# First loads reordered, small tables in one transfer with their own semaphores, first query multiply behind the mask's doubling

## What was changed

The gate weights `wg`, padded with zeros on the host, join the identity in `cst`. The small per-token tables, the modality ids and the modality bias join one array `tbl` with its own semaphore; `half` and `row` share another, `s_row`. The first gate logits wait for `cst` alone, and `prefix_sums` and `lanes` wait for `s_row`. The sync engine's list has a new order: query 4 goes ahead of the later masks, and masks, tables and loads 4 and 5 alternate. GpSimd's first query multiply waits for the end of the mask's doubling. ScalarE does three levels of the second powers group ahead of the first keys and four in step 1. The products of zeros go from 2 + 6 at the start and 4 in each of steps 0 and 1 to 2 + 8 at the start and 6 in step 0. The token biases move from step 3 to step 6.

```diff
@@ sync engine
             sp.dma_start(cst[:, :], cst_in).then_inc(s_cst, 16)
-            sp.wait_ge(s_wgz, 1)
-            sp.dma_start(wg[:, :, 0:E], w_gate.rearrange("(c p) e -> p c e", p=P)).then_inc(s_sml, 16)
             load_qk(3)
             load_kv(3)
+            load_qk(4)
             sp.wait_ge(s_pw, 29)
-            for h in range(4, H):
-                load_mask(h)
-            sp.dma_start(half[:, :], half_in).then_inc(s_cst, 16)
-            sp.dma_start(row[:, :], row_in).then_inc(s_cst, 16)
-            sp.dma_start(mod_raw[:, :, :], mod_id.rearrange("(t p) w -> p t w", p=P)).then_inc(s_mod, 16)
-            sp.dma_start(biases[:, :, :], mod_bias.rearrange("m e -> (m e)").partition_broadcast(P)
-                         .rearrange("p (m e) -> p m e", m=2)).then_inc(s_mod, 16)
-            for n in range(4, NH):
+            load_mask(4)
+            load_mask(5)
+            sp.dma_start(tbl[:, :], tbl_in).then_inc(s_tbl, 16)
+            load_kv(4)
+            load_qk(5)
+            load_kv(5)
+            load_mask(6)
+            load_mask(7)
+            sp.dma_start(half[:, :], half_in).then_inc(s_row, 16)
+            sp.dma_start(row[:, :], row_in).then_inc(s_row, 16)
+            for n in range(6, NH):
                 load_qk(n)
                 load_kv(n)
...
@@ GpSimd
-            pool.memset(wg[:, :, :], 0.0).then_inc(s_wgz, 1)
...
+                if n == 0:
+                    pool.wait_ge(s_dbl, 3 * 7 - 1)
                 pair = step_of(n)[1]
...
@@ ScalarE
-            def pair_powers(group):
-                for b in range(7):
+            def pair_powers(group, levels=range(7)):
+                for b in levels:
...
             pair_powers(0)
+            pair_powers(1, range(3))
             decayed_keys(0)
             for t in range(0, NH + 2):
                 if t == 1:
-                    pair_powers(1)
+                    pair_powers(1, range(3, 7))
...
@@ VectorE
-                if t == 3:
+                if t == 6:
                     token_biases()
...
@@ TensorE
             pe.wait_ge(s_zero, 1)
             keep_warm(2, BU)
-            keep_warm(6)
+            keep_warm(8)
...
                 if n == 0:
-                    pe.wait_ge(s_sml, 16)
-                    pe.wait_ge(s_cst, 48)
+                    pe.wait_ge(s_cst, 16)
...
             def prefix_sums(b):
+                if b == 0:
+                    pe.wait_ge(s_row, 32)
...
                     scores(t)
-                    if t < 2:
-                        keep_warm(4)
+                    if t == 0:
+                        keep_warm(6)
```

More of the change, by code:

```diff
@@ L17 @@
 C_ID = 0
[L18 to L22, removed]
+C_WG = P
+T_REV = 0
+T_TILE = T_REV + 8
+T_COUNT = T_TILE + 16
+T_TOK = T_COUNT + 16
+T_BIAS = T_TOK + 32
+T_MOD = T_BIAS + 16
 H_TRI, H_ONE, H_LANE = 0, P, 2 * P
@@ L31, in shape_constants @@
     n_slots = B * (-(-S // F_slot) + E - 1)
[L32 to L38, removed]
+    c = np.zeros((P, T_BIAS), np.float32)
+    c[:, T_REV:T_REV + E] = E - np.arange(E)
+    c[:, T_COUNT:T_COUNT + S // P] = 1 + np.arange(S // P)
+    c[:, T_TILE:T_TILE + S // P] = P * np.arange(S // P)
+    c[:, T_TOK:T_TOK + T // P] = P * np.arange(T // P)
+    c[:, T_TOK + T // P:T_TOK + 2 * (T // P)] = np.arange(P)[:, None]
     half = np.zeros((P, 3 * P), np.float32)
@@ L44, in shape_constants, with build @@
     row = np.concatenate([np.tril(np.ones((E, E))).reshape(-1), np.repeat(np.arange(n_slots), E)])
-    return {"cst": c, "half": half, "row": row.astype(np.float32).reshape(1, -1)}
-def build(nc, qk, kv, lam, mod_id, w_gate, mod_bias, w1, w2, w_in, w_out, cst_in, half_in, row_in, out):
+    return {"tbl": c, "half": half, "row": row.astype(np.float32).reshape(1, -1)}
+def build(nc, qk, kv, lam, w1, w2, w_in, w_out, cst_in, tbl_in, half_in, row_in, out):
     B, NPAIR, _, _, _, _ = qk.shape
@@ L84, in build @@
         ident = cst[:, C_ID:C_ID + P]
+        wg = cst[:, C_WG:C_WG + KC * 32].rearrange("p (c e) -> p c e", c=KC)
+        tbl = sb("tbl", [P, tbl_in.shape[1]])
+        biases = tbl[:, T_BIAS:T_BIAS + 2 * E].rearrange("p (m e) -> p m e", m=2)
+        mod_raw = tbl[:, T_MOD:T_MOD + 2 * NT].bitcast(I32).rearrange("p (t w) -> p t w", w=2)
         half = sb("half", [P, 3 * P], mybir.dt.int16)
@@ L89, in build @@
         row = sb("row", [1, row_in.shape[1]])
-        wg = sb("wg", [P, KC, 32])
         lgT = sb("lgT", [NCH * 32, 2, P])
-        mod_raw = sb("mod_raw", [P, NT, 2], I32)
         mod_bit = sb("mod_bit", [P, NT], I32)
@@ L95, in build @@
         mod_n = sb("mod_n", [P, NT])
-        biases = sb("biases", [P, 2, E])
         btok = sb("btok", [P, NT, E])
@@ L183, in build @@
         s_cst = sem("s_cst")
-        s_sml = sem("s_sml")
-        s_mod = sem("s_mod")
+        s_tbl = sem("s_tbl")
+        s_row = sem("s_row")
         s_lam = sem("s_lam")
@@ L208, in build @@
         s_lg = sem("s_lg")
-        s_wgz = sem("s_wgz")
         s_lt = sem("s_lt")
@@ L389, in token_parts @@
             def token_parts(b):
-                pool.wait_ge(s_cst, 48)
+                pool.wait_ge(s_tbl, 16)
                 pool.wait_ge(s_til, b + 1)
-                for z, column in enumerate((C_TOK, C_TOK + NT)):
+                for z, column in enumerate((T_TOK, T_TOK + NT)):
                     pool.tensor_tensor(id_parts[:, :, z, :], in_tile[:, :, :],
-                                       cst[:, column:column + NTB].unsqueeze(2).to_broadcast([P, NTB, NTB]), ALU.mult)\
+                                       tbl[:, column:column + NTB].unsqueeze(2).to_broadcast([P, NTB, NTB]), ALU.mult)\
                         .then_inc(s_idp, 1)
@@ L658, in token_biases @@
             def token_biases():
-                dve.wait_ge(s_cst, 48)
-                dve.wait_ge(s_mod, 32)
+                dve.wait_ge(s_cst, 16)
+                dve.wait_ge(s_tbl, 16)
                 link(dve.tensor_scalar(mod_bit[:, :], mod_raw[:, :, 0], 1, None, ALU.bitwise_and))
@@ L714, in expert_choice @@
                 link(dve.tensor_tensor(wgt[:, :, :], lg[:, :, :], mxb, ALU.is_equal))
-                rev = cst[:, C_REV:C_REV + E].unsqueeze(1).to_broadcast(shb)
+                rev = tbl[:, T_REV:T_REV + E].unsqueeze(1).to_broadcast(shb)
                 link(dve.tensor_tensor(wgt[:, :, :], wgt[:, :, :], rev, ALU.mult))
@@ L731, in positions @@
                 link(dve.tensor_tensor(in_tile[:, :, :], posf[:, :].unsqueeze(2).to_broadcast(sq),
-                                       cst[:, C_TILE:C_TILE + NTB].unsqueeze(1).to_broadcast(sq), ALU.is_ge))
+                                       tbl[:, T_TILE:T_TILE + NTB].unsqueeze(1).to_broadcast(sq), ALU.is_ge))
                 link(dve.tensor_reduce(tile1[:, :], in_tile[:, :, :], axis=AXX, op=ALU.add))
-                dve.tensor_tensor(in_tile[:, :, :], cst[:, C_COUNT:C_COUNT + NTB].unsqueeze(1).to_broadcast(sq),
+                dve.tensor_tensor(in_tile[:, :, :], tbl[:, T_COUNT:T_COUNT + NTB].unsqueeze(1).to_broadcast(sq),
                                   tile1[:, :].unsqueeze(2).to_broadcast(sq), ALU.is_equal).then_inc(s_til, 1)
@@ L738, in lanes @@
             def lanes(b):
+                if b == 0:
+                    dve.wait_ge(s_row, 32)
                 for z in range(2):
@@ L1221, in attention_layout @@
     return np.ascontiguousarray(qk), np.ascontiguousarray(kv)
-_NAMES = ["moe_modality_id", "moe_w_gate", "moe_modality_bias", "moe_w1", "moe_w2", "moe2_w_in", "moe2_w_out"]
+_NAMES = ["moe_w1", "moe_w2", "moe2_w_in", "moe2_w_out"]
 def kernel(**inputs):
@@ L1239 @@
     arrays |= {n: np.ascontiguousarray(inputs[n]) for n in _NAMES}
-    arrays["moe_modality_id"] = arrays["moe_modality_id"].view(np.int32).reshape(T, 2)
+    gate = np.zeros((P, D // P, 32), np.float32)
+    gate[:, :, 0:E] = np.asarray(inputs["moe_w_gate"]).reshape(D // P, P, E).transpose(1, 0, 2)
+    arrays["cst"] = np.concatenate([np.eye(P, dtype=np.float32), gate.reshape(P, -1)], axis=1)
     arrays |= shape_constants(B, S, H, E, SLOT_COLUMNS)
+    modality = np.ascontiguousarray(inputs["moe_modality_id"]).view(np.float32).reshape(T // P, P, 2)
+    arrays["tbl"] = np.concatenate([arrays["tbl"], np.tile(np.asarray(inputs["moe_modality_bias"]).reshape(1, -1), (P, 1)),
+                                    modality.transpose(1, 0, 2).reshape(P, -1)], axis=1)
     nc = bacc.Bacc("TRN2", target_bir_lowering=False, num_devices=1)
```

## The computation

```python
# attention, per 64-token block
intra = einsum('bhij,bhjd->bhid', einsum('bhic,bhjc->bhij', qb, kb) * Dmask, vb)
inter = einsum('bhic,bhce->bhie', qb * lam_pow, kv_state)
out   = intra + inter
kv_state = lam_block * kv_state + einsum('bhsd,bhse->bhde', kb * rev_pow, vb)
# mixture of experts, top 1
logits = x @ w_gate + modality_bias[modality_id]
e_idx  = argmax(logits, axis=1)
out[mask_e] = gate_w[mask_e, None] * (maximum(x[mask_e] @ w1[e], 0) @ w2[e])
# dense layer
h = x @ w_in
out = (h * clip(h + 3, 0, 6) / 6) @ w_out
```

## Where the time went without the edit

| | us |
|---|---|
| median of 3 runs | 503.25 (503.07 to 503.25) |
| profiled execution, own time | 500.86 |
| its span in the trace | 499.0 |
| PE busy in the span | 484.2 (97%) |
| VectorE, ScalarE, GpSimd busy | 249.4, 206.2, 51.4 |

### One profiled run, no edit

How to read it: one execution, slowest core, us unless ns; L and a number is a source line. 1 busy time by engine, 2 the same in 40 slices (tenths; PEclk the granted TensorE clock), 3 DMA queues, 4 the chain that set the end, 5 groups by cost and what they waited for, 6 DMA issues and landing times.

```text
span 499.0 us, 7949 instructions
## 1 busy us (share of the span) xinstructions
PE 484.2 (97%) x2973; PEld 417.6 (84%) x2976; DVE 249.4 (50%) x430; ACT 206.2 (41%) x340; POOL 51.4 (10%) x67
## 2 busy tenths in 40 slices
PE   7799999999999999999999999999999999999995
PEld 3587878998999999998888888888888888888883
DVE  6365966658544435436533444454334545543331
ACT  5345546225334425335433434443334444433331
POOL 2163360023000000000000000300000030000003
PEclk9999999999999999999999999999999999999999
DMA  7799879445343242422332222423322252310002
GB/s 226 125 328 302 268 245 353 171 143 155 122 137 110 86 169 85 149 103 85 123 128 88 84 85 84 170 96 123 117 88 84 84 169 84 107 63 3 0 0 85
DMA packets 48487, 65.19 MB, mean 131 GB/s; under 512 B 4802, under 2 KB 32579, under 8 KB 48451
## 3 DMA queue, kind: packets, MB, share of 16 engines
q1 hardware_dynamic: 39986, 54.87, 33.5%
q0 software_dynamic: 1920, 6.29, 3.7%
q10 hardware_dynamic: 6544, 3.54, 2.4%
HBM read 58.01 MB, written 6.29 MB: 129 GB/s over the span
## 4 chain that ended last, share of the span: by engine, by line
PE 89%; DVE 4%; DMA 2%; ACT 1%; SPq 1%; issue 1%; POOL 0%; ACTq 0%; DVEq 0%
PE ps L1103 13%; PE ps L1135 13%; PE ps L1105 13%; PE ps L1137 13%; PE ps L1104 13%; PE ps L1136 13%; PE ps L972 2%; PE ps L1073 2%; PE ps L1003 2%; PE ps L999 1%; PE ps L1064 1%; DMA w_raw<-in_moe_w 1%; PE ps L983 1%; PE ps L1017 1%; DMA row<-in_row 1%
## 5 line engine op out<-in xcount | busy, mean ns | idle before, releaser
L840 DVE TENSOR_TENSOR w_lo<-w_raw,w_hi 128x1024 fp32r<-128x1024 f32 x80 | 94.6, 1222 | 65.6 <-ACT w_hi L515 65.6
L1103 PE MATMUL ps<-x_hi,w_hi 128*128 128x512 f32 (+2 forms) x320 | 120.3, 376 | 1.9 <-DVE h_lo L870 1.1
L1105 PE MATMUL ps<-x_hi,w_lo 128*128 128x512 f32 (+2 forms) x320 | 119.2, 373 | 0.0
L1104 PE MATMUL ps<-x_lo,w_hi 128*128 128x512 f32 (+2 forms) x320 | 118.8, 371 | 0.0
L515 ACT ACTIVATE w_hi<-w_raw 128x1024 fp32r<-128x1024 f32 x80 | 80.5, 1052 | 53.1 <-PE ps L1137 50.9
L927 DVE SCALAR_TENSOR_TENSOR stage<-stage,ps 128x512 f32<-128x512 f32 x48 | 33.0, 687 | 101.2 <-ACT stage L605 100.2
L605 ACT ACTIVATE stage<-ps,half 128x512 f32<-128x512 f32 x48 | 33.1, 689 | 117.6 <-PE ps L1105 117.6
L1135 PE MATMUL ps<-w_hi,h_hi 128*128 128x512 f32 x192 | 75.9, 395 | 0.0
L1137 PE MATMUL ps<-w_hi,h_lo 128*128 128x512 f32 x192 | 75.4, 393 | 0.0
L1136 PE MATMUL ps<-w_lo,h_hi 128*128 128x512 f32 x192 | 74.7, 389 | 0.0
L1103 PEld LDWEIGHTS ps<-x_hi,w_hi 128*128 128x128 f32 x320 | 60.1, 188 | 10.5 <-issue 1.3
(11 more groups left out here) (141 smaller groups left out, 465.5 us busy)
## 6 DMA issues: line engine op xcount, KB each, us to landing
w_raw<-in_moe_w SPq DMA_DIRECT2D x32, 512.0 KB, 4.7
w_raw<-in_moe_w_in SPq DMA_DIRECT2D x24, 512.0 KB, 3.3
w_raw<-in_moe_w_out SPq DMA_DIRECT2D x24, 512.0 KB, 4.8
qk_in<-in_qk SPq DMA_DIRECT2D x16, 384.0 KB, 5.5
kv_in<-in_kv SPq DMA_DIRECT2D x15, 384.0 KB, 5.3
x_scratch<-stage ACTq DMA_DIRECT2D x16, 192.0 KB, 5.5
kv_in<-in_kv ACTq DMA_DIRECT2D x1, 384.0 KB, 3.9
mask<-powers SPq DMA_DIRECT2D x6, 64.0 KB, 4.6
```

Of the source, the lines that this page charges most:

```text
L840: dve.tensor_tensor(w_lo[p % 2][:, part, :], w_raw[p % 4][:, part, :], w_hi[p % 2][:, part, :].bitcast(F32), ALU.subtract).then_inc(s_wlo, 1)
L1103: pe.matmul(bank_out, sh_, mh_, start=(z == 0), stop=False)
L1104: pe.matmul(bank_out, sh_, ml_, start=False, stop=False)
L1105: ins = pe.matmul(bank_out, sl_, mh_, start=False, stop=(z == len(pairs) - 1))
```

## On the chip

The kernel now needs 1.5% less time.

The changed kernel took 493.96 us (median of 4 runs, 493.38 to 498.02) against 503.16 us for the kernel before (501.2 to 503.25, 4 runs). The ratio is 0.9853 (95% interval 0.9826 to 0.9879), so it is faster, and the time lies in the predicted range of 493.7 to 498.7 us, 0.26 us above its lower end.

A forecast was written before the change was run, and what follows sets the result against it. Attention steps 0 to 3 were taken to hold the gain, with TensorE alone setting the pace from step 4. Step 4 starting 8.3 us earlier, less 0.4 us for late transfers, gave 495.3 us, range 493.7 to 498.7.

The forecast's parts named there:

- The wait for the tables: First gate logits waiting for the small tables: removing this takes away 2.5 us of TensorE idling and the half clock after it.
- The doubling of the mask: Mask doubling on VectorE before step 0: without GpSimd's multiply beside it, 0.7 us off each of two levels, mask 1.5 us earlier.
- The longer warm-up: Start of attention: unbroken products of zeros bring the full clock sooner; step 0's scores ran 1.66 us, step 2's 0.94 us.
- The lead at step 4: Attention step 4 starts near 19.8 us instead of 28.1 us, 8.3 us saved, which should reach the end whole.
- the allowance: The 0.4 us of the saving that the prediction gave back for transfers that land late.
- the way to lose everything: In-order sync queue: stalls of 2.5 us plus 1.2 us half-clock work at three steps, 504.5 us; slower given 0.02.

## Afterwards

### Why the prediction was right, and where its sum was not

**The main cause.** The change is faster by 1.5% (ratio 0.9853, interval 0.9826 to 0.9879) because TensorE no longer stalls for microseconds early in attention. About half of the gain came from two parts of the change made together: the first gate logits stopped waiting for the last small table, and the query of step 4 was issued ahead of the tables. With the separate semaphores alone the kernel took 501.63 us against 501.96 us (ratio 0.9991, nothing); with the new load order added, 498.44 against 502.45 us (0.9924, interval 0.9896 to 0.9953). With the old load order put back into the whole change it took 499.06 against 502.45 us (0.9938, interval 0.9921 to 0.9956). The order is thus worth about 4.3 us when it is taken out of the whole change (0.0085 of 502 us), and 3.4 us when it is added to the separate semaphores (0.0067). The new order without the separate semaphores was not run. In the changed kernel the first gate logits ran at 14.89 us and the last small table was issued at 21.71 us, so they would have waited for it; that is argued and not shown.

The other half, 3.6 us (0.0071 of 502 us), lies in the rest of the change. The late token biases and the delayed query multiply are worth about 1 us each, neither clear of the scatter. The merged small transfers and the three levels of powers that ScalarE does earlier were not run by themselves, so their worth is open. The powers bear on the path: the issue of masks 4 and 5 waits for them and holds back the keys of step 4, and it came at 11.52 us in the changed kernel, at 12.74 us with the query multiply put back, and at 13.70 us with only the semaphores and the order changed.

**The wait for the tables, 2.5 us and the half clock behind it, as a term of its own.** The prediction counted the removed wait in full. This was the step of the sum that failed. Taken away alone, the wait only moved: TensorE then idled 3.59 us for the query of step 4, issued at 21.4 us behind the masks and tables, and after it ran at a granted clock of 0.54 between 24 and 31 us. The prediction spoke of the new order as the risk of the change; the runs showed that it was the condition of the gain.

**The doubling of the mask, 1.5 us, by keeping GpSimd's first query multiply behind it.** Right in mechanism and size on the path. A pair of doublings took 0.60 us instead of 1.35 us, and step 0's state products started at 8.85 us against the 9.0 us forecast. With the query multiply put back beside the doubling, step 2 started 1.56 us later. In the median that run took 495.9 us with a ratio of 0.9874, so the loss of about 1.1 us is not clear of the scatter: the intervals overlap.

The Trainium skill's page "SBUF — State Buffer" (section "Who interferes with whom") says that a VectorE instruction with two SBUF inputs contends with a GpSimd instruction that reads SBUF, through a port pair that they share. The trace agrees: 0.61 us alone and 1.35 us beside the multiply, while masking, with one of its two inputs in PSUM, took 1.02 us for a pair with and without GpSimd beside it.

**The longer warm-up, which was to bring the full clock to step 0.** Not borne out as a cause. With the old products of zeros put back the kernel took 494.45 us (0.9842), step 0's scores ran at full speed (0.94 us) and step 2 started only 0.43 us later. In another execution the long warm-up went with slow scores (1.65 us). The time of step 2 was forecast well (12.4 us, measured 12.21 us), but the part put down to the warm-up was not its doing. What else made steps 0 and 1 shorter is in part luck: the profiled execution of before, from whose 17.27 us for step 2 the prediction counted, had the low clock there. Three kernels that kept the old start (semaphores alone changed; order too; late biases too) started step 2 at 15.75, 15.61 and 14.33 us in their traces.

The Trainium skill's page "TensorE: Matmul & The Clock Gate" (section "What's actually happening") says that the point at which the clock rises differs from run to run, since its monitor does not start with the kernel. The traces agree: step 0's scores took 0.94, 0.98, 1.15, 1.65 or 1.66 us in the profiled executions of the kernels here.

**The lead at step 4, 8.3 us, and 0.4 us given back.** The prediction had TensorE alone set the pace from step 4 on. Step 4 led by 8.93 us, but 2.35 us were given back by step 7, six times the allowance. Late keys and queries of steps 4 to 6 are most of the cause: TensorE waited 0.58, 0.47 and 0.86 us for them, or for ScalarE behind them, in the changed kernel, and one small table held the sync queue for 3.55 us ahead of the loads of step 6. With that table and the next one moved behind the loads of step 8, 1.1 us came back in the trace. The rest stays open. What the prediction named as the way to lose everything does not add up: three stalls of 2.5 + 1.2 us are 11.1 us, which on top of 495.3 us make 506.4 us and not 504.5 us.

**What was not in the sum.** The small operations of the token biases moved from step 3 to step 6. With only the semaphores and the order changed they met GpSimd's memsets, and one of them took 3.59 us instead of 0.17 us, after which TensorE waited 2.24 us. The traces show this wait gone when the biases are late; its worth of about 1 us is not clear of the scatter of the times.

**Why the time still fell in the range.** The mis-sized terms lay inside the estimate of when step 4 would start, which was near (19.8 us forecast, 19.13 us measured). The traces differ by 6.9 us, below the forecast of 7.9 us, and the medians by 9.2 us. That the time came out so near the lower end is in part luck: in the three later comparisons the kernel before had medians of 501.96 to 502.45 us and not 503.16 us, and the range of 5 us was wide enough for either difference. The profiled execution of before was one of its quicker ones; that executions of before differ in how long the low clock lasted after the idle stretch fits their mean clocks of 0.986 to 0.996, but was not shown run by run.

### What to carry to other kernels

A wait that is taken off a path is worth only the distance to the next one. Look up when the next step's transfer is issued, and move that as well. In an in-order transfer queue small tables belong behind the loads that a near step needs, and they should not share a semaphore with what is needed early. An idle stretch of 2.5 to 4 us cost TensorE twice here, since the granted clock was about half (0.50 to 0.60) in the stretch behind it.

### What the runs showed of the hardware that was not expected

- A VectorE operation with a single small input (12 elements on each partition, 0.17 us alone) was held for 3.59 us across three GpSimd operations in a row, a multiply and two memsets, and ended at 25.44 us, as the second memset did (25.41 us). With other timing three such operations took 0.89, 1.36 and 1.36 us, each ending with a GpSimd operation. The page "SBUF — State Buffer" of the Trainium skill (section "Who interferes with whom") says that casts and operations with a scalar can contend with GpSimd, and that the later one waits for the earlier one to end. The single waits of 1.36 us agree; the wait across three operations is longer than that.
- TensorE's clock fell from 2.4 to 1.2 GHz after idle stretches of 2.47 us (the kernel before), 3.59 us (semaphores alone changed) and 3.94 us (old load order put back); the granted clock behind them was 0.60, 0.50 and 0.50. The changed kernel's idle stretches of 0.5 to 0.9 us left it at full. In between, the length of one stretch did not tell: with only the biases moved back it was 0.66 behind two waits of 1.46 and 0.49 us, and with only semaphores, order and biases changed it stayed at 1.00 behind a wait of 1.05 us. In the first 20 us of before the profile's granted clock reads 1.00, although the same twelve score products took 1.66 us there and 0.94 us later: in that stretch the record is no guide to the clock.
- The issue of the same 96 KB table took the sync engine 0.58 to 3.55 us. What was issued just ahead of it does not settle it: behind the loads of step 8 it took 0.58 us, and behind masks 6 and 7 it took 3.55 us in the changed kernel but 0.64 us with only the biases moved back, in the same order of the queue. Why was not tried.
